# Attention and two MoE-style layers in one kernel: five exchanges in the queues around tile 2

**Profiler page.** How to read it: one execution, slowest core, us unless ns; L and a number is a source line. 1 busy time by engine, 2 the same in 40 slices (tenths; PEclk the granted TensorE clock), 3 DMA queues, 4 the chain that set the end, 5 groups by cost and what they waited for, 6 DMA issues and landing times.

```text
span 715.6 us, 12902 instructions
## 1 busy us (share of the span) xinstructions
PE 708.2 (99%) x4718; PEld 678.1 (95%) x4718; DVE 477.4 (67%) x848; ACT 410.4 (57%) x842; POOL 391.2 (55%) x400
## 2 busy tenths in 40 slices
PE   8999999999999999999999999999999999999998
PEld 7879999999999998999999999999999999999998
DVE  5987777767777777746966554645555699754650
ACT  6997777677777776674634343344433487245340
POOL 3785554544455455885848976849566947300000
PEclk9999999999999999999999999999999999999999
DMA  8826654655555435224223423505226765896812
GB/s 321 293 104 220 218 210 177 201 197 207 194 177 189 177 133 179 84 95 154 89 104 107 168 95 107 184 30 185 85 101 243 266 231 193 319 324 207 278 67 89
DMA packets 57562, 125.25 MB, mean 175 GB/s; under 512 B 4768, under 2 KB 31136, under 8 KB 57504
## 3 DMA queue, kind: packets, MB, share of 16 engines
q1 hardware_dynamic: 55392, 121.33, 48.3%
q10 hardware_dynamic: 2112, 3.15, 1.3%
HBM read 75.04 MB, written 34.21 MB: 153 GB/s over the span
## 4 chain that ended last, share of the span: by engine, by line
PE 94%; DMA 3%; DVE 2%; ACT 0%; issue 0%; POOL 0%; SPq 0%; POOLq 0%
PE banks L693 37%; PE banks L854 18%; PE banks L679 15%; PE banks L644 12%; PE banks L630 4%; DMA early<-in_early 2%; PE banks L665 2%; PE banks L596 2%; PE banks L597 2%; PE banks L615 1%; PE banks L577 1%; DMA ln_bits<-solu 1%; PE banks L613 0%; DVE stats L1260 0%; PE banks L663 0%
## 5 line engine op out<-in xcount | busy, mean ns | idle before, releaser
L693 PE MATMUL banks<-xs_hi,w_hi 128*128 128x384 f32 x504 | 169.5, 336 | 0.0
L693 PE MATMUL banks<-xs_hi,w_lo 128*128 128x384 f32 x504 | 169.3, 336 | 0.0
L693 PE MATMUL banks<-xs_lo,w_hi 128*128 128x384 f32 x504 | 169.1, 336 | 0.0
L693 PEld LDWEIGHTS banks<-xs_hi,w_hi 128*128 128x128 f32 x504 | 94.7, 188 | 0.5 <-DVE xs_lo L1291 0.3
L693 PEld LDWEIGHTS banks<-xs_lo,w_hi 128*128 128x128 f32 x504 | 94.7, 188 | 0.0
L693 PEld LDWEIGHTS banks<-xs_hi,w_lo 128*128 128x128 f32 x504 | 94.7, 188 | 0.0
L679 PE MATMUL banks<-lnt_hi,wout_hi 128*128 128x256 f32 (+1 forms) x288 | 85.2, 296 | 0.0
L854 PE MATMUL banks<-lot_hi,wo_hi 128*128 128x384 f32 x252 | 84.7, 336 | 0.0
L854 PE MATMUL banks<-lot_hi,wo_lo 128*128 128x384 f32 x252 | 84.5, 335 | 0.0
L854 PE MATMUL banks<-lot_lo,wo_hi 128*128 128x384 f32 x252 | 84.4, 335 | 0.0
L872 ACT ACTIVATE g_sum<-banks 128x384 f32<-128x384 f32 x84 | 41.2, 490 | 74.6 <-PE banks L693 58.5
(11 more groups left out here) (116 smaller groups left out, 1723.4 us busy)
## 6 DMA issues: line engine op xcount, KB each, us to landing
lot_raw<-unit_scratch SPq DMA_DIRECT2D x63, 384.0 KB, 4.7
qk_raw<-in_qk SPq DMA_DIRECT2D x28, 768.0 KB, 4.1
unit_scratch<-st_sums SPq DMA_DIRECT2D x18, 576.0 KB, 4.8
ln_bits<-solu SPq DMA_DIRECT2D x30, 256.0 KB, 2.5
fold_bits<-fold SPq DMA_DIRECT2D x28, 256.0 KB, 2.3
unit_scratch<-st_even SPq DMA_DIRECT2D x18, 384.0 KB, 2.5
unit_scratch<-st_odd SPq DMA_DIRECT2D x18, 384.0 KB, 3.2
w_raw<-in_wb SPq DMA_DIRECT2D x12, 512.0 KB, 3.5
```

What stands on the lines that cost most here:

```text
L693: last = mm(ps[n % 2], w_of[l][:, k * P:(k + 1) * P], x_of[r][:, k * HALF:(k + 1) * HALF], start=start and k == 0 and i == 0, stop=k == 1 ...
```

**Old kernel.**

| what | value |
|---|---|
| median of 3 runs | 718.43 us |
| the profiled execution | 717.54 us, its span 715.6 us |
| TensorE (PE) busy | 708.2 us, 99% of the span |
| VectorE (DVE) busy | 477.4 us, 67% |
| ScalarE (ACT) busy | 410.4 us, 57% |
| GpSimd (POOL) busy | 391.2 us, 55% |
| PE's waits in the first 80 us | 1.9 us for `early` (DMA), 1.1 us for `xt_lo` (L1238), 1.1 us for `solu` (L1387) |
| PE's granted clock | 9 tenths or more in all 40 slices; 1.0 over the execution |

**Reference program.**

```python
scores = scale * q @ k.T + bias        # 4 batches, 8 heads, 576 positions, 64 per head; masked outside the window
attn = exp(scores - max); attn = attn / (sum(attn) + 1e-9)
x = (attn @ v)                          # 2304 tokens x 512
h = x @ w_in                            # w_in 512 x 1024
sm = softmax(h); solu = h * sm
ln = (solu - mean(solu)) / sqrt(var(solu) + 1e-6) * g_ln
x2 = ln @ w_out                         # 1024 x 512
g, val = x2 @ w_gate, x2 @ w_val        # 512 x 1536
result = (silu(g) * val) @ w_out2       # 1536 x 512
```

**Patch.**

`hidden` now waits for the high part of x only, and for the low part from its third product on. On ScalarE `x_hi_part(2, 0)` goes ahead of `copy_prev(3, 1, 1)`. On VectorE `invert_sums(3, 0)` and `x_lo_part(2, 0)` go ahead of `find_stats(1, 1)`. On GpSimd `scale_probs(3, 0)` goes ahead of `find_factor(1, 1)`. On TensorE half of `hidden(2, 1, 0)` (two of its four chunks) goes ahead of `transpose_ln(1, 0, 1)`. Nothing is added to the computation. The wait in `hidden` is changed for every tile, the rest for the opening alone.

```diff
@@ hidden (TensorE)
                 if n == 0 and chunks[0] == 0:
-                    pe.wait_ge(x_done, t + 1)
+                    pe.wait_ge(x_hi, t + 1)
                     wait(pe, solu_done, t)
...
                     for k, (l, r) in enumerate(PASSES):
+                        if n == 0 and c == 0 and k == 2:
+                            pe.wait_ge(x_done, t + 1)
@@ opening (TensorE)
                 hidden(2, 0, 0)
                 transpose_probs(3, 0)
+                hidden(2, 1, 0, range(0, 2))
                 transpose_ln(1, 0, 1)
-                hidden(2, 1, 0)
+                hidden(2, 1, 0, range(2, CM))
                 transpose_ln(1, 1, 1)
                 transpose_probs(3, 1)
@@ opening (ScalarE)
                 exp_scores(3, 0)
+                x_hi_part(2, 0)
                 copy_prev(3, 1, 1)
-                x_hi_part(2, 0)
                 piece(7)
@@ opening (VectorE)
                 ln_lo(0, 0, 0, 0)
+                invert_sums(3, 0)
+                x_lo_part(2, 0)
                 find_stats(1, 1)
-                x_lo_part(2, 0)
                 scale_variance(1, 1)
-                invert_sums(3, 0)
                 select_own(3, 1, 1)
@@ opening (GpSimd)
                 piece(6)
+                scale_probs(3, 0)
                 find_factor(1, 1)
-                scale_probs(3, 0)
                 split_qk(4, 0, 0)
```

**Predicted.** TensorE, busy for 99% of the span, was taken to set the time. About 0.8 us won and 1.4 us lost gave 0.6 us more: 719.0 us, range 717.3 to 720.5.

**After the run.** About level: a run takes 0.22% more time than it did.

The changed kernel takes 719.98 us (median of 12 runs, 718.9 to 721.28), the kernel before, beside it, 718.16 us (12 runs, 717.28 to 719.78). The ratio is 1.0022, interval 1.0013 to 1.0031: slower by 0.9 to 2.2 us. The profiled executions have spans of 717.0 and 715.6 us, 1.4 us apart.

A forecast was written before the change was run, and what follows sets the result against it.

The forecast's parts named there:

- run to run noise: Whole kernel: 0.6 us more is 0.1%, well inside 0.3%, in which run to run differences are as large; chance 0.91.
- The gain of 0.8 us, by an earlier low part of x: TensorE, tile 2's product: first two products fit into the wait for the low part; the third comes about 0.8 us earlier.
- all behind it: TensorE: everything behind the third product of tile 2 also comes about 0.8 us earlier.
- the low part, now free of the statistics, right behind it: about 42.3 to 43.0: VectorE: tile 2's low part of x directly follows the high part, at 42.3 to 43.0 instead of 42.63 to 43.27.
- The price of the late statistics: Tile 1's statistics start about 42.9, not 41.08; TensorE waits 1.1 us, second transposes 0.6 to 0.7 us later; about 1.4 lost.
- The half product in front of the first transposes: TensorE: moved in front to cover tile 1's later scaling; TensorE would reach the shared bank by about 49.3.
- The way to the other side: Tile 1's scaling comes early enough that the bank is free when TensorE arrives; the 0.8 us stay won, 717.6 us.

**Why the prediction was right, and one term too small.**

The measured outcome is 1.0022 times the time before (718.16 to 719.98 us); 719.0 had been forecast, with 717.3 to 720.5 as the range. The loss is three times the 0.6 us forecast. It lies in the range because the range reached 2 us above the time before, and not because the sum was close; and it is not run to run noise, as the forecast had it, since the interval is 0.9 to 2.2 us.

**The main cause** is that tile 1's statistics on VectorE were put behind tile 2's low part of x. Their result goes through GpSimd, ScalarE, TensorE, ScalarE and VectorE before the PSUM bank is free in which the second set of transposes is made. With the statistics alone put back in front of the reciprocals and the low part, and every other exchange left in, the kernel took 718.7 us (ratio to the kernel before 1.0003, interval 0.9994 to 1.0013). The second set of transposes then stood 8.44 us behind a fixed instruction ahead of the stretch (the transposes that run behind tile 2's product with v), against 9.70 with the change and 8.26 before: 1.26 of the 1.44 us lost. Of the 1.44 us, 0.57 come from an addition that was blocked ahead of the low part and made the statistics later still (below). The other 0.87 are there without that block.

**The gain of 0.8 us, by an earlier low part of x: nearly right in size, but mostly not collected.** TensorE's third product, the first that needs the low part, came 0.25 us earlier, not 0.8 (2.06 us behind the fixed instruction, 2.31 before). With the addition ahead of the low part made in four narrow pieces it came 0.82 us earlier (1.49). Not "all behind it" came as much earlier: the third product now starts behind a gap of its own, the fourth follows it after 0.34 us where it was 0.24, and the instruction behind this half product (transposes of tile 3's probabilities) started 0.70 us earlier, and in the changed kernel 0.14.

**The step that failed** is "the low part, now free of the statistics, right behind it: about 42.3 to 43.0". The exchange put a 128x4 addition in front of it, and moved that from 43.62 us, when GpSimd had ended its long subtraction, to 41.63, in the middle of it. The addition took 1.19 us instead of 0.16 and ended at 42.82, with the subtraction (42.80). The low part started at 42.96 and the statistics at 43.53 in place of the forecast 42.9. This added 0.57 us to the loss, by two runs that take it away differently: with the addition as four pieces of 128x1 the second set of transposes stood 9.13 us behind the fixed instruction, and with GpSimd's subtraction cut in two, so that it ended 0.06 us after the wide addition's start, 9.12 us, against 9.70. Their times, 718.72 us (interval of the ratio 0.9996 to 1.0024) and 718.93 us (0.9995 to 1.0013), are too coarse to show 0.57 us; the traces show it.

The Trainium skill, page "SBUF — State Buffer", section "Who interferes with whom", says that VectorE and GpSimd share a pair of SBUF ports, that a scalar operation of VectorE in a two-port mode takes this pair, and that whoever comes second is blocked until the other's instruction ends. By that rule the traces agree: 42.82 beside 42.80, and in the kernel before 17.90 beside 17.88. Which mode the addition ran in no trace shows.

This could have been seen ahead. The kernel before has one 128x4 addition of 1.42 us, at 16.48, among additions with a median of 0.161 us, and it too lies under a long GpSimd instruction. A median hides it; the longest one of a group shows it.

**The price of the late statistics: about 1.4 us forecast, near 1.6 measured once the blocked addition is set aside.** The forecast had the second set of transposes 0.6 to 0.7 us late. With the narrow additions it came 0.87 us late (9.13 less 8.26), although TensorE had been 0.70 us earlier in front of tile 3's transposes: 0.70 + 0.87 = 1.57. The chain was followed rightly link by link, and two links were a little short. From the start of the statistics to the end of the shift it takes 3.79 us with the low part in between and 3.37 without, 0.42 less, where the forecast took off the low part's whole duration, 0.64, and had 3.2. And the transposes start 0.15 us after the end of the subtraction that frees the bank (50.98 after 50.83), where the forecast had nothing.

**The half product in front of the first transposes** was said to fill TensorE's wait for the scaling, and it does, but this buys little: with the product whole again TensorE waited 1.55 us instead of 0.17 ahead of the first set, and the second set came only 0.18 us later (9.88 against 9.70). In the changed kernel the chain, not TensorE, sets when the second set can start. That kernel took 719.72 us (ratio 1.0015, interval 1.0006 to 1.0024).

**The way to the other side**, in which the bank is free when TensorE arrives, did not happen: TensorE waited 1.02 us for it. With the statistics in front no wait is listed any more, though the set still starts 0.15 us after the bank is free (50.57 after 50.42), the distance it also has where it waits. And the low part is then no earlier than with the change (third product at 2.10 us behind the fixed instruction), so the time is that of the kernel before and not below it.

**Nothing is made good behind the stretch.** The delay of 1.47 us at the second set is still 1.47 us at the next product with `w_out`, and the spans differ by 1.4; TensorE is busy for 99% of the span.

The medians stand 1.8 us apart and the traces 1.44. The interval of 0.9 to 2.2 us holds both; whether there is anything beyond the 1.44 these runs do not show.

**What to carry to other kernels.**

When an instruction is moved ahead of another in one queue, follow the one that is moved back to its last consumer: here up to 0.8 us at one wait was paid with a chain over four engines that ended at a shared bank and cost about twice that. And before a short VectorE instruction is moved in time, look at what GpSimd runs at its new place: its duration is not a constant that goes with it. Such a block shows as a long duration and not as a wait, so it is found by the longest instruction of a group, or by two ends that coincide.

**What the runs showed of the hardware that was not expected.**

- A 128x4 float32 addition of a constant, SBUF to SBUF, took 1.19 us when it was started 1.17 us ahead of the end of a GpSimd subtraction, 0.16 us with GpSimd idle (43.62 in the kernel before), and 0.17 and 0.20 us when GpSimd's instruction ended 0.06 and 0.18 us after its start. Size does not protect it: it has four elements in each partition.
- The same addition on 128x1 is not held up. Four of them took 0.34 us together beside the same subtraction, and one took 0.14 in the kernel before.
- A 128x4 reciprocal, SBUF to SBUF, took 0.18 us at 42.24 while the subtraction ran to 42.94. The two statistics instructions of 128x512 took 1.27 us together at 41.08 in the kernel before, wholly beside GpSimd's subtraction, and all 36 of the kernel took between 0.669 and 0.687 us each. The low part's subtraction from PSUM took 0.69 us at 42.59, partly beside it, and no more than 0.693 us in any of its 18 places in the kernel before.
